# Sixteen-head bucketed attention and two MLPs on one core: SyncE's transfers reordered, mask rows and denominators sent by way of DRAM, small work moved between engines

### What is the reference?

```python
# q, k, v: (2, 8, 768, 64); proj: (64, 6); all float32
q_bits = (einsum('bhsd,dk->bhsk', q, proj) > 0)
k_bits = (einsum('bhsd,dk->bhsk', k, proj) > 0)
q_bucket, k_bucket = sum(q_bits * powers), sum(k_bits * powers)   # powers = 2 ** arange(6)
mask = q_bucket[..., :, None] == k_bucket[..., None, :]
scores = where(mask, q @ k.T / sqrt(64), -1e9)
attn = exp(scores - max(scores))
attn = attn / (sum(attn) + 1e-9)
x = (attn @ v), heads side by side                 # (2, 768, 512)
# MLP 1
h = maximum(x @ w_in, 0);  u, v = halves of h      # w_in: (512, 1024)
v_n = (v - mean(v)) / sqrt(var(v) + 1e-6)
x = (u * (w_spatial @ v_n + b_spatial)) @ w_out    # w_spatial: (768, 768), w_out: (512, 512)
# MLP 2
xn = (x - mean(x)) / sqrt(var(x) + 1e-6) * g_ln
out = x + maximum(xn @ w_ch1, 0) @ w_ch2           # w_ch1: (512, 2048)
```

### What does the change do?

SyncE: in `during` the load of v and the load of the next q and k stand earlier, `rden_to_all` serves the head before last and no longer follows the `rden_to_rows` of the same head, which is now last; the load for the hash stands behind `store_bits`. Rows by way of DRAM: the bits of a head (128x192) are written to DRAM in one transfer and read into `Q2` and `KL` in two, in place of eight transfers from SBUF to SBUF. Denominators: VectorE copies the row sums (128x6), GpSimd makes the denominators from the copy, VectorE inverts them as 128x6, and they go to DRAM as single elements; TensorE's transpose of the sums is gone. First head: `first_planes` makes its bits straight into the rows where `Q2` and `KL` want them, so it needs no row transfer; the warm-up is 4 matmuls where it was 24; the loads are in another order and `proj` is loaded from ScalarE's queue. Bits from head 2 on: ScalarE copies the hash out of PSUM and GpSimd makes the bits. GpSimd splits weight pieces in heads 2, 4, 6, 8 (four pieces, where it split seven in heads 3 to 15) and completes head pairs in heads 5 to 15. The loops are cut at six steps in place of four. Left out below are declarations, bounds of waits and the calls that follow from the rest.

```diff
@@ -375,10 +384,11 @@
         def _(sp):
             for start in (pt_split, x_done, added, h_lo, w2_done):
                 sp.sem_inc(start, START)
-            sp.sem_inc(rden_done, 1)
-            for start in (rden_out, *moved):
+            for start in (rden_out, row_in[0], *moved):
                 sp.sem_inc(start, 16)
             sp.sem_inc(scores_ready, SCORES_START)
+            for start in (hash_mm, bits_made, hash_copied):
+                sp.sem_inc(start, 1)
             def load_head(hh, s):
...
@@ -399,16 +409,21 @@
                 sp.wait_ge(hash_mm, hh)
                 load_both(qk_raw, hh, qk_in)
+            def store_bits(hh):
+
+                sp.wait_ge(bits_made, hh + 1)
+                sp.dma_start(bit_rows[hh, :, :], f32(bits[hh % 2][:, :])).then_inc(bits_out[hh % 2], 16)
+
             def spread_rows(hh):
                 s = hh % 2
-                sp.wait_ge(bits_made, hh + 1)
+                sp.wait_ge(bits_out[s], 16 * ((hh + 1) // 2))
                 if hh >= 2:
                     sp.wait_ge(scores_ready, SCORES_START + T * (hh - 1))
-                for g in range(G):
-                    cols, at = slice(g * W, (g + 1) * W), g * QUAD
-                    sp.dma_start(f32(Q2[s][D:D + MASK, cols]), f32(bits[s][at:at + MASK, :])).then_inc(row_in[s], 16)
-                    sp.dma_start(f32(KL[s][D:D + MASK, cols]), f32(bits[s][at + MASK:at + 2 * MASK, :])).then_inc(row_in[s], 16)
+                rows = bit_rows[hh, :, :].rearrange("(g r) w -> r g w", g=G)
+                for dst, first in ((Q2[s], 0), (KL[s], MASK)):
+                    sp.dma_start(f32(dst[D:D + MASK, :]).rearrange("r (g w) -> r g w", g=G),
+                                 rows[first:first + MASK, :, :]).then_inc(row_in[s], 16)
             def repeat_q(hh):
...
@@ -431,8 +446,9 @@
             def rden_to_rows(hh):
-                sp.wait_ge(rden_done, hh + 2)
-                sp.dma_start(rden_rows[hh, :].rearrange("(t p) -> t p", t=T), rden[:, :]).then_inc(rden_out, 16)
+                sp.wait_ge(rden_done, hh + 1)
+                sp.dma_start(rden_rows[hh, :].rearrange("(t p) -> p t", t=T), rden[:, :],
+                             allow_slow_non_contiguous=True).then_inc(rden_out, 16)
             def rden_to_all(hh):
...
@@ -444,21 +460,27 @@
             def during(h):
+                if h + 2 < HEADS:
+                    sp.wait_ge(head_split, PARTS * (h + 1))
+                    load_v(h + 2, h % 2)
                 if h > 0:
                     move(h - 1, 0)
-                    rden_to_rows(h - 1)
-                    move(h - 1, 1)
-                    rden_to_all(h - 1)
+                if h > 1:
+                    rden_to_all(h - 2)
+                if h + 3 < HEADS:
+                    sp.wait_ge(head_split, PARTS * (h + 1) + 4)
+                    load_head(h + 3, (h + 1) % 2)
+                if h + 2 < HEADS:
+                    store_bits(h + 2)
                 if h + 3 < HEADS:
                     load_qk(h + 3)
+                if h > 0:
+                    move(h - 1, 1)
                 if h + 2 < HEADS:
                     spread_rows(h + 2)
                     repeat_q(h + 2)
-                    sp.wait_ge(head_split, PARTS * (h + 1))
-                    load_v(h + 2, h % 2)
-                if h + 3 < HEADS:
-                    sp.wait_ge(head_split, PARTS * (h + 1) + 4)
-                    load_head(h + 3, (h + 1) % 2)
+                if h > 0:
+                    rden_to_rows(h - 1)
             def load_pair(g):
...
@@ -470,26 +492,22 @@
                 sp.wait_ge(w2_split, 2 * (g - 1))
                 load_pair(g)
-            sp.wait_ge(planes_clear, 1)
-            for a in range(4):
-                rows = slice(a // 2 * D, (a // 2 + 1) * D)
-                sp.dma_start(planes[rows, a * NB:(a + 1) * NB], proj).then_inc(planes_in, 16)
-            load_both(qk_raw, 0, qk_in)
             load_head(0, 0)
-            load_both(Pe[1], 1, qk1_in)
-            sp.wait_ge(rows_clear, 4)
+            load_both(qk_raw, 1, qk_in)
+            load_head(1, 1)
             sp.dma_start(cst[:, :], consts[:, 0:P]).then_inc(consts_in, 16)
-            load_head(1, 1)
+            load_v(0, 0)
+            store_bits(1)
+            load_qk(2)
+            repeat_q(1)
             spread_rows(1)
-            load_qk(2)
-            load_v(0, 0)
-            repeat_q(1)
             sp.dma_start(g_col[:, :], g_ln).then_inc(g_in, 16)
             load_v(1, 1)
             sp.wait_ge(head_split, 4)
             load_head(2, 0)
             for h in range(HEADS + 1):
                 during(h)
+            rden_to_all(HEADS - 1)
             sp.wait_ge(x_done, START + NP)
             for k in range(KD):
                 sp.dma_start(Xlate[:, k, :], Xun[k][:, :]).then_inc(late_in, 16)
...
@@ -539,6 +557,14 @@
                     lo_of(KL[s][0:D, :], k_raw[s][0:D, :], KH[s][0:D, :], head_split)
                 pool.wait_ge(head_split, n + 4)
+            def make_bits(hh, s):
+
+                pool.wait_ge(hash_copied, hh + 1)
+                if hh >= 3:
+                    pool.wait_ge(bits_out[s], 16 * ((hh - 1) // 2))
+                nc.gpsimd.tensor_scalar(bits[s][:, :], signs[s][:, :], least[:, :], weight[:, :],
+                                        ALU.is_ge, ALU.mult).then_inc(bits_made, 1)
+
             def split_v(hh, s):
                 n = PARTS * hh
...
@@ -549,6 +575,16 @@
                 pool.wait_ge(head_split, n + 5)
                 lo_of(Vs[s][:, :, D:P], v_raw[s][:, :, :], Vs[s][:, :, 0:D], head_split)
                 pool.wait_ge(head_split, n + 6)
+
+            def denominators(hh):
+
+                pool.wait_ge(sums_copied, hh + 1)
+                if hh > 0:
+                    pool.wait_ge(rden_done, hh)
+                nc.gpsimd.tensor_scalar(den_part[:, :], sum_copy[hh % 2][:, :], DEN_EPS, S * EVERY_KEY, ALU.min,
+                                        ALU.max).then_inc(den_parted, 1)
+                pool.wait_ge(den_parted, hh + 1)
+                nc.gpsimd.tensor_tensor(den[:, :], den_part[:, :], sum_copy[hh % 2][:, :], ALU.add).then_inc(den_done, 1)
             def complete(p):
...
@@ -646,14 +682,20 @@
                 if hh == 1:
                     for n in range(2):
                         load_piece(n)
-                elif hh % 2:
-                    split_piece((hh - 3) // 2)
-                elif hh >= 4:
-                    complete((hh - 4) // 2)
+                elif hh % 2 == 0 and 2 <= hh < 2 + 2 * KD:
+                    split_piece(hh // 2 - 1)
+                elif hh >= 5 and hh % 2:
+                    complete((hh - 5) // 2)
+                if hh >= 2:
+                    denominators(hh - 2)
+                if 1 <= hh < HEADS - 1:
+                    make_bits(hh + 1, (hh + 1) % 2)
                 split_v(hh, s)
+            denominators(HEADS - 2)
+            denominators(HEADS - 1)
             for p in range(NP - 2, NP):
                 complete(p)
-            for n in range(NP - 1, PIECES):
+            for n in range(KD, PIECES):
                 if n == KD + T - 2:
                     pool.wait_ge(late_in, 16 * KD)
                 split_piece(n)
...
@@ -708,11 +750,13 @@
                                             src[:, g * W:(g + 1) * W], start=True, stop=True)
                 last.then_inc(hash_mm, 1)
-            def turn_sums(hh, s):
-
-                pe.wait_ge(rden_done, hh + 1)
-                nc.tensor.transpose(bank[0:T, HASH_BANK, SPARE:SPARE + P], sums[:, T * s:T * (s + 1)],
-                                    ident).then_inc(sums_turned, 1)
+            def first_planes(src, side, to):
+
+                for c in range(2):
+                    last = nc.tensor.matmul(bank[FIRST_BITS:FIRST_BITS + MASK, to + c, 0:C],
+                                            planes[:, side * MASK:(side + 1) * MASK], src[:, c * C:(c + 1) * C],
+                                            start=True, stop=True)
+                last.then_inc(first_hash, 1)
             def transposes(g, n):
...
@@ -986,21 +1020,23 @@
             pe.wait_ge(warm_ready, 1)
             warm(8)
             pe.wait_ge(planes_signed, 1)
+            pe.wait_ge(q_in[0], 16)
+            first_planes(q_raw[0], 0, 0)
+            pe.wait_ge(k_in[0], 16)
+            first_planes(k_raw[0], 1, 2)
             pe.wait_ge(qk_in, 32)
             hash_planes(qk_raw)
-            warm(24)
+            warm(4)
+            pe.wait_ge(first_rows, 2)
             scores(0, 0)
-            pe.wait_ge(bits_made, 1)
-            pe.wait_ge(qk1_in, 32)
-            hash_planes(Pe[1])
             scores(1, 0)
             pe.wait_ge(consts_in, 16)
-            steps(0, range(4), False, first=True)
+            steps(0, range(T), True)
             with pe.Fori(0, NP - 2) as pair:
-                steps(pair, range(4, TILES + 4), True)
-            steps(NP - 2, range(4, TILES), True)
```

(117 more changed lines are left out.)

3 lines of the change are left out of this document (removed).

### What did one profiled run look like?

How to read it: one execution, slowest core, us unless ns; L and a number is a source line. 1 busy time by engine, 2 the same in 40 slices (tenths; PEclk the granted TensorE clock), 3 DMA queues, 4 the chain that set the end, 5 groups by cost and what they waited for, 6 DMA issues and landing times.

```text
span 713.5 us, 11867 instructions
## 1 busy us (share of the span) xinstructions
PE 654.2 (92%) x3584; PEld 574.4 (81%) x3584; DVE 471.7 (66%) x891; ACT 321.4 (45%) x674; POOL 356.6 (50%) x308
## 2 busy tenths in 40 slices
PE   6499879897989889989999999799999989999997
PEld 2287768786778778879988998788889878898886
DVE  2388868886978787393475378565555797655634
ACT  0278767785867677142144334532222432323210
POOL 1076858686856552470002024286556775666630
PEclk9699999999999999999999999999999999999999
DMA  5174555555454552430000002012211114111102
GB/s 140 37 230 115 152 149 146 159 155 146 133 149 132 149 130 70 157 104 37 1 0 1 1 2 93 24 60 90 87 59 60 60 50 157 60 59 66 53 1 89
DMA packets 29126, 63.59 MB, mean 89 GB/s; under 512 B 5632, under 2 KB 13536, under 8 KB 29088
## 3 DMA queue, kind: packets, MB, share of 16 engines
q1 hardware_dynamic: 27552, 57.54, 26.7%
q0 software_dynamic: 1344, 5.51, 2.7%
q10 hardware_dynamic: 192, 0.07, 0.0%
HBM read 47.92 MB, written 3.19 MB: 72 GB/s over the span
## 4 chain that ended last, share of the span: by engine, by line
PE 60%; DMA 12%; DVE 11%; issue 7%; SPq 7%; ACT 1%; ACTq 1%; DVEq 1%; POOLq 0%
PE bank L681 17%; PE bank L682 16%; PE bank L683 16%; DMA rden_rows<-rden 4%; DMA qk_raw<-kkT 4%; PE bank L724 2%; DMA Q<-Qs 2%; SPq L411 2%; SPq L410 2%; DVE PTl L1256 2%; PE bank L700 2%; PE bank L701 2%; PE bank L738 2%; DVE negated L1241 1%; DVE rden L1277 1%
## 5 line engine op out<-in xcount | busy, mean ns | idle before, releaser
L1241 DVE TENSOR_SCALAR_CACHE_REDUCE negated<-bank 128x768 bf16<-128x768 f32 x96 | 91.1, 949 | 39.6 <-PE bank L701 37.2
L1017 ACT ACTIVATE PTh<-bank 128x384 fp32r<-128x384 f32 x192 | 86.1, 492 | 56.3 <-PE bank L724 54.0
L1256 DVE SCALAR_TENSOR_TENSOR PTl<-bank,PTh 128x384 fp32r<-128x384 f32 x192 | 97.9, 549 | 6.2 <-ACT PTh L1017 5.4
L1022 ACT ACTIVATE Pe<-bank,neg_max 128x768 f32<-128x768 f32 x96 | 86.6, 902 | 10.5 <-DVE negated L1241 10.3
L724 PE MATMUL bank<-cst,Pe 128*128 128x128 f32 x576 | 86.7, 285 | 2.2 <-DVE PTl L1256 1.6
L700 PE MATMUL bank<-KH,Qs 128*128 128x384 f32 x192 | 69.4, 361 | 19.7 <-DMA Q<-Qs 14.9
L681 PE MATMUL bank<-BH,W1H 128*128 128x384 f32 x224 | 76.6, 342 | 6.8 <-DVE U4s L1394 2.6
L724 PEld LDWEIGHTS bank<-cst,Pe 128*128 128x128 f32 x576 | 68.0, 144 | 16.8 <-DVE PTl L1256 9.4
L681 PE MATMUL bank<-W2H,Hh 128*128 128x512 f32 x192 | 74.9, 390 | 2.6 <-DVE Hl L1400 1.4
L682 PE MATMUL bank<-BL,W1H 128*128 128x384 f32 x224 | 76.2, 340 | 0.0
L683 PE MATMUL bank<-W2H,Hl 128*128 128x512 f32 x192 | 76.2, 397 | 0.0
(11 more groups left out here) (150 smaller groups left out, 1505.8 us busy)
## 6 DMA issues: line engine op xcount, KB each, us to landing
w_pair<-w_ch SPq DMA_DIRECT2D x16, 1024.0 KB, 4.8
q_raw<-qqT SPq DMA_DIRECT2D x16, 384.0 KB, 3.9
k_raw<-kkT SPq DMA_DIRECT2D x16, 384.0 KB, 5.7
v_raw<-v SPq DMA_DIRECT2D x16, 192.0 KB, 3.1
Xun<-OT SPq DMA_DIRECT2D x32, 96.0 KB, 3.8
Rden<-rden_rows SPq DMA_DIRECT2D x16, 192.0 KB, 3.3
out<-Y SPq DMA_DIRECT2D x12, 256.0 KB, 2.0
qk_raw<-qqT SPq DMA_DIRECT2D x15, 192.0 KB, 3.6
```

The source lines that it names most:

```text
L1017: nc.scalar.activation(dst, src, ACT.Copy).then_inc(done, 1)
L1022: nc.scalar.activation(Pe[n % 2][:, :].rearrange("p (c n) -> p c n", c=2), bank[:, 2 * (n % 2):2 * (n % 2) + 2, 0:C], ACT.Exp, bias=neg_ma ...
L1241: nc.vector.tensor_scalar(halves(negated[:, :]), bank[:, 2 * (n % 2):2 * (n % 2) + 2, 0:C], -SCALE, NO_MATCH, ALU.mult, ALU.min, accum_out ...
L1256: nc.vector.scalar_tensor_tensor(out=PTl[m][part], in0=pt(n, j).rearrange("p (k q) -> p k q", k=HC), scalar=EVERY_KEY, in1=f32(PTh[m][part ...
```

### How fast was the old version?

| | |
|---|---|
| time, median of 3 (lowest to highest) | 717.44 us (716.93 to 717.89) |
| the profiled execution, time / span | 715.25 us / 713.5 us |
| TensorE matmul, busy | 654.2 us, 92% |
| TensorE weight load, busy (overlaps) | 574.4 us, 81% |
| VectorE, busy | 471.7 us, 66% |
| GpSimd, busy | 356.6 us, 50% |
| ScalarE, busy | 321.4 us, 45% |
| last-ending chain | TensorE 60%, DMA 12%, VectorE 11%, issue 7%, SyncE's queue 7% |

### Did it help?

The kernel now needs 3.2% more time.

| | before | after |
|---|---|---|
| time, median of 4 (lowest to highest) | 717.18 us (716.41 to 717.89) | 738.88 us (737.85 to 743.83) |
| the profiled execution, span | 713.5 us | 737.7 us |
| TensorE matmul, busy | 654.2 us, 92% | 658.2 us, 89% |
| VectorE, busy | 471.7 us | 457.9 us |
| GpSimd, busy | 356.6 us | 376.8 us |

The ratio is 1.0316, 95% interval 1.0268 to 1.0365: slower, where 686 us was forecast.

What follows compares the result with a forecast made beforehand. TensorE, busiest at 57.2 of 65 us, was taken as held up by SyncE's order. Gains of 20 (heads), 5 (first two), 2 (last two) and 8 us (start), less 2 to 4, gave about -32: 686 us, 8 in 10 within 677 to 703.

Steps and rivals of the forecast that it cites:

- SyncE's wait for the denominators: In SyncE's order per head: it delays the Q copy to 11 us after the denominators' transfer; the change takes it out.
- TensorE's waits of 21.3 us for the Q copy and the hash operand: Over twelve attention heads: 14.4 us for the Q copy and 6.9 us for the hash operand, both to go.
- 3 us were forecast to be won back: Twelve attention heads: perhaps 3 us of slow TensorE clock (0.97 granted) regained, with the gaps.
- a load on the DMA engines: Attention heads: 768 single-element writes a head load DMA engines already 54% busy; part of the way to slower.
- The way to slower: Attention heads paced by GpSimd or DMA at 17.3 us where one takes 16.25: about 726 us; chance of slower 0.04.
- The start: Before the first maximum: bits made in place bring its wait's end from 21.59 to about 13 us, 8 us less.
- The first two heads: First two attention heads: 8.3 us of idle TensorE at a clock of 0.81, about 5 us to gain.
- The heads: Twelve attention heads: 21.3 us of waits and perhaps 3 us of slow clock lost, 20 us kept as gain.
- Behind the attention: Colder matmuls, slower handoffs and weight pieces GpSimd splits after the attention: together 2 to 4 us against the gain.
- feared as the pace of the heads: Attention heads: GpSimd, at 47.9 of 65 us, gets bits, denominators and waits for them, and might pace a head at 17.3 us.

### Why was the prediction wrong?

The main cause of the slower time is one transfer of 3 KB. The change writes a head's 768 inverse denominators to DRAM as single elements of 4 B side by side, and that write takes 9.5 us to land (9.46 us in the chain, twice, behind the attention), where the six rows of 512 B took 1.7 to 4.0 us in the chain of the kernel before. With the write alone turned into 128 rows of 24 B (which permutes the divisors, nothing else) the changed kernel took 660.8 us; as it stands it takes 738.9 us. So this write costs 78 us, and everything else in the change together gains about 55 us. In the profiles of the two, 79.7 us apart, 62.5 of them lie in the heads (the last split begins at 293.5 and at 231.0 us), and 14.5 between there and the spatial product of the first MLP.

Step by step:

- **The prediction took SyncE's wait for the denominators out of the sum: their read is issued a head later, each transfer was to have most of a head's time, and TensorE's waits of 21.3 us for the Q copy and the hash operand were to go. This step failed.** It did not price the element write on SyncE's path, and the read still stands early in the pass behind the write. SyncE's waits for the write rose from 26.7 us in all to 124.1 us. TensorE's waits for the hash operand rose from 6.9 to 27.9 us over the stretch from 55 to 250 us; with those for the Q copy, which fell from 14.4 to 6.9, it waited 34.8 us. The bits took about 5 us to reach DRAM on the same path. So a pass comes to 18.9 us a head, where TensorE needs 13.7 (with 24 B rows read with a stride, from the first maximum at 16.2 us to the last split at 234.6 us, over sixteen). TensorE's granted clock fell too, where 3 us were forecast to be won back from it: from 120 to 185 us it was 0.87, before the change 0.97, with 24 B rows 1.00.
- **The place of SyncE's wait is not the cost.** With the read moved to where nothing waits behind it the time stayed at 736.2 us, and with the write given to ScalarE's queue as well, at 739.5 us. The loads of the next q, issued close behind or beside the element write, then landed in 12.2 and 10.9 us, where they took 3.9 us with 24 B rows. The write held up other transfers, whether SyncE or ScalarE issued it.
- **The number of elements is not the cost either.** The prediction counted the 768 single-element writes as a load on the DMA engines. The same 768 writes put 64 B apart land in about 2.6 us, and the kernel takes 662.1 us; 16 B apart, 663.9 us; 8 B pairs side by side, 665.1 us. In these runs many small writes were slow only where they lay close together in DRAM; by what mechanism, and over how long a stretch, stays open. The Trainium skill, "DMA: Bandwidth & Descriptors", section "Rules for kernel authors", says that a strided last dimension lowers to one descriptor per element and should be rearranged to be contiguous. That rule points at this write, but goes by the number of descriptors; here 768 writes took 9.5 us side by side and 2.6 us apart.
- **The way to slower was named, and given a chance of 0.04.** It had a head paced at 17.3 us by GpSimd or by DMA engines loaded by the elements, 726 us in all; measured were 18.9 us and 738.9 us. DMA was the right one of the two, but the 17.3 us had no working behind it, and load was the wrong measure: the DMA engines' busy share is 0.00 for the last 6.4 us of such a write. The question was how long one transfer takes to land. A write of a shape that no row of the trace shows has no price there, and the forecast should have been wide for that reason.
- **The gains forecast were there, and too small.** The start: the first maximum was forecast to move from 21.6 to 13 us and came at 15.4 us, 6 us gained for 8. The first two heads: from 22 to 55 us TensorE ran 218 matmuls against 156, about 9 us of work at 147 ns each, for 5 forecast. The heads: with 24 B rows read with a stride, TensorE's waits for transfers fell from 21.3 to 2.0 us, and the attention's last split began 51 us earlier than before (at 234.6 us, it was 285.2). The whole change came to 663.6 us then, 52 us below the kernel before where about 32 were forecast; so with the write priced right the sum would still have missed, on the fast side of its range. SyncE's order alone, put into the kernel before, gave 26.6 of the 52 (691.6 us for 718.2). No run divides the other 26, but the profiles place most of them early: against the kernel before with the new order alone, the first maximum came 6 us sooner, and from 22 to 55 us TensorE ran 221 matmuls at a granted clock of 1.00 against 129 at 0.76, about 13 us of work; from 120 to 185 us the two are level, 424 and 422.
- **Behind the attention** 2 to 4 us were forecast for the start's handoffs, cold matmuls and the weight pieces together. TensorE waited 15.6 us for the pieces. Two element writes of 9.5 us stand in a row before the last head pair can be completed, and the pieces stand behind it. With seven pieces split during the heads as before, the wait was still 11.0 us and the time 741.8 us; with 24 B rows and the pieces as changed this wait did not occur.
- **GpSimd** was feared as the pace of the heads. With the 24 B rows read with a stride it was busy 58.3 of 65 us, TensorE 63.0 at its side, and TensorE had no wait for it from 55 to 250 us.

### What carries over to other kernels?

Write results to DRAM in runs, not as neighbouring single elements: a transposing write of 3 KB (one that reverses the order of the two dimensions on its way) looked too small to matter, took 9.5 us and slowed the transfers beside it. Keep the contiguous shape of the source and let the reader take the stride; here GpSimd's product then took 2.25 us in place of 1.85, and the kernel 663.6 us in place of 738.9. When one engine issues nearly all transfers, price each wait in its order by its landing time, and the transfers that run beside it, before counting the gain of a new order.

### What did the runs show of the hardware that had not been expected?

- The landing time of 768 writes of 4 B to DRAM went by how closely they lay: 9.5 us with sixteen in 64 B, 2.7 to 3.7 us with four, 2.5 to 2.7 us with one, and no less at 512 B apart.
- While such a write was under way, transfers of another queue were slow too: with the write in ScalarE's queue, q in SyncE's landed in 10.9 us, where it took 3.9 with 24 B rows. The elements' own packets filled 2.6% of the DMA engines' time; SyncE's filled 73.0% for 7.58 MB, where 62.2% moved 11.25 MB.
- The DMA engines recorded no packet in the last 5 us or more of the last two such writes (from 298.5 to 303.6 us and from 308.5 to 314.9 us), so their busy share does not show this time.
- GpSimd made the 128x192 bits in 1.01 us, VectorE in 0.48 us. What this costs in the time no run shows apart; with 24 B rows TensorE had no wait for GpSimd from 55 to 250 us.
